# Attention kernel: where TensorE turns a finished tile's rows within a step

**Trace summary.** How to read it: one execution, slowest core, us unless ns; L and a number is a source line. 1 busy time by engine, 2 the same in 40 slices (tenths; PEclk the granted TensorE clock), 3 DMA queues, 4 the chain that set the end, 5 groups by cost and what they waited for, 6 DMA issues and landing times.

```text
span 806.1 us, 17742 instructions
## 1 busy us (share of the span) xinstructions
PE 774.7 (96%) x5959; PEld 743.0 (92%) x5959; DVE 484.2 (60%) x1288; ACT 466.0 (58%) x984; POOL 527.7 (65%) x500
## 2 busy tenths in 40 slices
PE   7999996399999999999999999999999999999997
PEld 7888885299999999999999999999999999999997
DVE  6999998796775776477547864785476513330001
ACT  5777775152774287428743873377337735763554
POOL 8888882667775378528852885288528863965564
PEclk9999998589999999999999999999999999999999
DMA  6777693130140041004000400040004004100000
GB/s 194 224 216 207 200 330 123 63 134 2 48 140 1 30 157 30 2 30 160 28 11 21 167 20 21 12 168 20 31 1 172 16 30 157 30 2 30 1 1 29
DMA packets 33741, 65.68 MB, mean 81 GB/s; under 512 B 4561, under 2 KB 20945, under 8 KB 33281
## 3 DMA queue, kind: packets, MB, share of 16 engines
q1 hardware_dynamic: 27072, 50.36, 19.0%
q0 software_dynamic: 3136, 9.64, 3.7%
q10 hardware_dynamic: 3456, 4.72, 1.6%
HBM read 55.26 MB, written 9.44 MB: 80 GB/s over the span
## 4 chain that ended last, share of the span: by engine, by line
PE 88%; DVE 5%; issue 3%; DMA 1%; ACT 1%; SPq 1%; POOL 0%; POOLq 0%; DVEq 0%; ACTq 0%
PE o_ps L1521 8%; PE o_ps L1523 8%; PE o_ps L1522 8%; PE m_ps L1501 6%; PE m_ps L1505 6%; PE m_ps L1509 6%; PE m_ps L1443 3%; PE o_ps L1461 3%; PE m_ps L1441 3%; PE o_ps L1462 3%; PE o_ps L1463 3%; PE m_ps L1444 3%; PE a_ps L647 3%; PE y_ps L614 2%; PE last_bank L1501 2%
## 5 line engine op out<-in xcount | busy, mean ns | idle before, releaser
L1117 POOL TENSOR_TENSOR t_lo<-whole,t_hi 128x384 fp32r<-128x384 f32 x190 | 212.5, 1120 | 84.1 <-ACT t_hi L1206 82.4
L1149 POOL TENSOR_TENSOR whole<-whole,below 128x384 f32<-128x384 f32 x126 | 136.1, 1080 | 130.4 <-ACT below L1246 128.6
L1521 PE MATMUL o_ps<-w_out_hi,t_hi 128*128 128x384 f32 x375 | 126.5, 337 | 0.2 <-POOL t_lo L1117 0.2
L1523 PE MATMUL o_ps<-w_out_hi,t_lo 128*128 128x384 f32 x375 | 125.5, 335 | 0.0
L1522 PE MATMUL o_ps<-w_out_low,t_hi 128*128 128x384 f32 x375 | 125.4, 334 | 0.0
L1501 PE MATMUL m_ps<-y_hi,w_in_hi 128*128 128x384 f32 x288 | 99.1, 344 | 0.0
L1505 PE MATMUL m_ps<-y_hi,w_in_low 128*128 128x384 f32 x288 | 96.5, 335 | 0.0
L1242 ACT ACTIVATE whole<-m_ps 128x384 f32<-128x384 f32 x96 | 47.1, 490 | 64.9 <-PE m_ps L1509 62.7
L1205 ACT ACTIVATE whole<-m_ps 128x384 f32<-128x384 f32 x48 | 23.6, 492 | 91.5 <-PE m_ps L1441 82.3
L1246 ACT ACTIVATE below<-below 128x384 f32<-128x384 f32 x127 | 66.8, 526 | 16.7 <-ACT below L1243 0.8
L1521 PEld LDWEIGHTS o_ps<-w_out_hi,t_hi 128*128 128x128 f32 x375 | 70.4, 188 | 0.9 <-issue 0.8
(11 more groups left out here) (291 smaller groups left out, 1903.8 us busy)
## 6 DMA issues: line engine op xcount, KB each, us to landing
w_raw<-w SPq DMA_DIRECT2D x16, 1536.0 KB, 7.2
f_in<-f_t SPq DMA_DIRECT2D x48, 96.0 KB, 2.4
k_in<-k_t SPq DMA_DIRECT2D x48, 96.0 KB, 2.5
q_in<-q_t SPq DMA_DIRECT2D x48, 96.0 KB, 2.4
v_in<-v_rows SPq DMA_DIRECT2D x24, 192.0 KB, 2.7
x_scratch<-x_row ACTq DMA_DIRECT2D x24, 192.0 KB, 2.6
w_in_raw<-w_in SPq DMA_DIRECT2D x1, 3072.0 KB, 10.7
w_out_raw<-w_out SPq DMA_DIRECT2D x1, 3072.0 KB, 20.9
```

The costliest lines, as they stand in the source:

```text
L1117: nc.gpsimd.tensor_tensor(t_lo[n % RING][:], whole[n % 3][:], t_hi[n % RING][:], ALU.subtract).then_inc(lo_made, 1)
L1149: nc.gpsimd.tensor_tensor(tile[:], tile[:], below[m % 2][:], ALU.subtract).then_inc(g_made, 1)
L1521: nc.tensor.matmul(o_ps[t][:], hi[:, rows], w_out_hi[:, m, :], start=(m == 0), stop=False)
L1523: ins = nc.tensor.matmul(o_ps[t][:], lo[:, rows], w_out_hi[:, m, :], start=False, stop=(m == MI - 1))
```

**Timings so far.**

| what | value |
|---|---|
| time, median of 3 | 808.53 us (807.85 to 808.54) |
| profiled execution: time, span | 807.84 us, 806.1 us |
| granted TensorE clock, mean | 0.98 |
| 80 to 100 us: busy TensorE, VectorE, ScalarE, GpSimd | 20.00, 18.30, 14.69, 16.36 us |
| granted clock, 80 to 100 us | 1.00 |
| chain that ended last, TensorE's share of the span | 88% |

**Computes.**

```python
f = 1.0 / (1.0 + np.exp(-f_logit))
state = np.zeros((B, H, D, D), dtype=np.float32)
for t in range(S):
    state = f[:, :, t, :, None] * state + np.einsum('bhd,bhe->bhde', k[:, :, t], v[:, :, t])
    y[:, :, t] = np.einsum('bhd,bhde->bhe', q[:, :, t], state)
# B, H, S, D = 4, 8, 768, 48; y becomes x, 3072 rows of 384, and then:
x = _moe_ref(x=x, **moe_kwargs)      # eight experts, each takes 384 tokens
return _moe2_ref(x=x, **moe2_kwargs)
```

**Change tried.** On TensorE `turned` (tile s-5) moves from the head of a step to the place between `turned_keys` and `scores`. On ScalarE `row_parts` and `store_rows`, which read its bank and send the rows out, go from five steps behind to six, and the steps behind the loop take tile 2 of the last batch as well.

```diff
 # ScalarE, step(o, b, s)
-                if 5 <= s:
-
-                    pb, c = at(b, o, 5)
-                    row_parts(pb, c, xr_ps, s >= 6)
+                if 6 <= s:
+
+                    pb, c = at(b, o, 6)
+                    row_parts(pb, c, xr_ps, True)
                 if 4 <= s:
 
                     pb, c = at(b, o, 4)
                     channel_parts(pb, c, s >= 6)
-                if 5 <= s:
-                    pb, c = at(b, o, 5)
+                if 6 <= s:
+                    pb, c = at(b, o, 6)
                     store_rows(pb, c)
...
             run_steps(act, step, tiles + 2)
             end = batches - 1
+            row_parts(end, 2, xr_ps, True)
+            store_rows(end, 2)
             channel_parts(end, 4, True)
...
 # TensorE
             def step(o, b, s):
-                if 5 <= s:
-                    pb, c = at(b, o, 5)
-                    turned(pb, c, xr_ps, s == 5, number(pb, c) if s >= 6 else None)
                 if 4 <= s:
                     pb, c = at(b, o, 4)
                     from_state(pb, c, s == 4)
...
                 if s in (2, 3):
                     keep_awake(16 if s == 2 else 4)
+                if 5 <= s:
+                    pb, c = at(b, o, 5)
+                    turned(pb, c, xr_ps, s == 5, number(pb, c) if s >= 6 else None)
                 if 3 <= s:
                     pb, c = at(b, o, 3)
                     scores(pb, c, s == 3)
```

**Effect.** The edit cost 1.6% of the run time.

| what | before | after |
|---|---|---|
| time, median of 5 | 808.53 us (807.85 to 809.32) | 820.61 us (820.25 to 823.22) |
| ratio after to before | | 1.0158, 95% interval 1.0147 to 1.0169 |
| profiled execution: time, span | 807.84 us, 806.1 us | 820.25 us, 818.4 us |
| output of tile 23 begins (`from_tile`) | 129.28 us | 141.80 us |
| TensorE busy, 80 to 100 us | 20.00 us | 17.11 us |

The kernel is 12.1 us slower by the medians. In the profiled executions the attention stage ends 12.5 us later; behind it the two run alike.

What follows compares the result with a forecast made beforehand. TensorE, always busy between 80 and 100 us, was taken to bound the attention stage. Lost cover of 18 x 0.49 + 3 x 1.08 = 12.1 us on 808.5 gave 820.5, or slightly less: 820.3 us predicted, range 816.5 to 823.

Steps and rivals of the forecast that it cites:

- 1.49 us from scores to output, 0.49 us uncovered per step: Attention steps: masks take 1.49 us from scores' end to `from_tile`; `from_state` covers 1.00, so 0.49 us waits, 18 times.
- 1.08 us more at each first tile: A batch's first tile, without `from_state`: the existing 0.4 us wait grows by the turn's whole 1.08 us, three times.
- The change removes no work from TensorE, so its times stay: TensorE in the attention stage: the turn of 1.08 us only moves ahead of the scores, so only added waiting counts.
- Nothing else should bind: Attention stage: besides TensorE's waits for the masks, no other engine or limit was expected to set the time.
- ScalarE reads the rows later and finds its bank in time: ScalarE reads rows a step later but early in its step, so the next turn finds its bank free; no cost.
- VectorE has about 5.0 us of work per step and may eat a few tenths: VectorE's 5.0 us of work fits steps growing to about 5.5 us; it may eat a few tenths in shorter steps.
- The routing starts from the last rows, so the delay passes through: Behind the attention stage: TensorE's epilogue order stays and routing starts from the last rows, so the delay should pass through.
- The way out that was named for the other side: ScalarE, VectorE and GpSimd gain a microsecond for keys and queries; if they set steps, 808.5 or 807 us; same 0.03, faster 0.03.

**Why the prediction was right, and where its sum was not.**

The main cause, stated outright: the change took 1.08 us of TensorE work out from between the scores and the output from the tile. VectorE needs 1.49 us from the end of the scores to hand the masked scores over, and only the product with the state (1.00 us) is left to lie over it. TensorE, busy for all of 80 to 100 us before, waits 0.41 to 0.50 us in a usual step and 1.5 us at a batch's first tile after, 11.1 us in all. Halving VectorE's masks alone (the kernel then leaves out part of its output) brought the changed kernel from 820.6 to 810.5 us. Putting the turned keys (about 0.5 us) where the turn had been brought it to 813.1 us, with the turn and ScalarE's reading as changed. Either undoes most of the loss without touching the turn; 1.6 us of each gain come from the clock, which fell in the changed kernel and not in these two.

Point by point:

- *1.49 us from scores to output, 0.49 us uncovered per step.* Right: measured 1.49 us in usual steps, up to 1.58 in some; steps without turned keys grew by 0.48 us. The first step lost its turn and should have become 0.59 us shorter; it became 0.20 shorter, since its product with the state waited 0.66 us.
- *1.08 us more at each first tile.* Right in the wait, 0.41 us before and 1.49 to 1.50 after; the step itself grew by 0.90.
- *The change removes no work from TensorE, so its times stay.* This step failed. The work is the same, but not the time that it takes: the turned keys and the turn follow each other now, and both load weights of 112 rows over the whole array, while the scores and the product with the state work on parts of it, 48 rows each. The turn's weight loads begin at 105.78, 0.34 us behind the start of the keys' products (105.44); before, the scores' weight loads began 0.53 us behind it (117.12 to 117.65). So a step with keys is 0.18 us shorter: usual steps grew by 0.30 us, not 0.49, and with the masks halved they were 4.9 us against 5.08 before the change. Over 17 such steps (three of them into a first tile) it is 3 us, which the sum lacked. The page "TensorEngine Tiling (Array Packing)" of the Trainium skill, section Key Properties, says that changing the tiling mode drains TensorE; these rows agree. Loads ran ahead where the shapes on both sides use the array alike: keys and turn, and also the output from the tile and the state's products (loads at 63.48, products at 63.59 us before the change). Behind the other groups they did not. That the mode is the reason is argued from this; no experiment changed it alone.
- *Nothing else should bind.* This failed too, for the clock, which was not considered. At the third wait of 1.5 us, and not at the first two, the granted clock fell (0.50 from 115 to 118 us), and the step took 6.96 us; with full-size unused products in the wait it took 5.37 us at a clock of 1.00. That is 1.6 us. All four profiles of kernels with the changed order and its waits as they were show it at the same place. Small products of 16 columns kept TensorE busy and the clock fell all the same. Waits of 0.96 us, in the kernels with halved masks and with the turned keys in the turn's old place, did not bring it down. Single executions of the changed kernel that took 822.7 and 823.2 us had a lower mean clock (0.976 against 0.979), so it may fall more often in some; that is not shown.
- *ScalarE reads the rows later and finds its bank in time.* True in all steps but one. ScalarE's first store of rows took 2.7 us to issue instead of 0.34, which held back a copy, the reading of the rows and with it the turn (0.82 us of waiting for its bank): about 1.1 us.
- *VectorE has about 5.0 us of work per step and may eat a few tenths.* Its work was put too high: busy 18.30 of 20 us is 4.65 us in a step of 5.08. Some usual steps grew by 0.38 instead of 0.30 us, 0.5 us in all. What sets these 0.08 us was not settled.
- *The routing starts from the last rows, so the delay passes through.* Right: 12.5 us at the end of the stage, 12.1 us in all.

So the forecast of 820.3 us met 820.6 us with the right mechanism, but that it came so close was luck: a saving of 3 us was missed, and 1.6 us of lower clock, 1.1 us of slow issue, 0.5 us in some usual steps and 0.5 us at the start and in the first step, missed as well, filled the gap. With the saving alone the sum would have been about 9 us, 817.5 us, still in the stated range.

The way out that was named for the other side, that ScalarE, VectorE and GpSimd would use the extra microsecond and set the steps themselves, did not come about: VectorE waited 14.7 us for scores in the changed kernel. It holds in the other direction: in the kernel before, with the turned keys moved behind its turn, TensorE had slack, VectorE set some steps, and the kernel took 807.8 us against 808.5.

Left open: why the first store of rows is slow to issue. It took 2.2 to 2.9 us in every kernel whose first store of rows lies in the loop, and at most 0.42 us in the kernels with one ahead of it. An extra store ahead of the loop, small or of the same shape, did not cure it. Left open as well: why the clock fell at the third wait of 1.5 us and not at the first two.

**What to carry to other kernels.**

When an engine is full, look at what each of its pieces of work lies over before moving one: add up the time from the release of the helper engine to its answer, and the work left in between. A product that depends on nothing recent is worth most right behind the one whose result another engine must treat. Price also the neighbours it gets, since a group of products can cost less behind one that uses the array alike (here 0.18 us), and read each new wait for what it does to the clock.

**What the runs showed of the hardware that was not expected.**

- Turned keys followed by the turn cost 0.18 us less than keys followed by scores: the turn's weight loads began 0.34 us behind the start of the keys, the scores' 0.53 us. In the other order it is much the same: behind the turn the keys' loads began 0.88 us from its start (98.57 to 99.45), those of the product with the state 1.08 us.
- The granted clock can fall while TensorE is 100% busy: with 8 products of 16 columns in place of the wait at a first tile, 8.00 of 8 us were busy, by modelled ends, at a mean clock of 0.87. With nine products of 128 columns there it stayed at 1.00.
- One issue of a store on ScalarE's queue took 2.2 to 2.9 us where the others took 0.34 to 0.39, in the same place in each kernel of this order.
